# Diagonal blocks of a score tile: four VectorE copies a chunk, or four DMAs

### Which function is being tuned?

```python
# q, k, v, a_re, a_im: (4, 8, 768, 48)
mag = np.sqrt(a_re * a_re + a_im * a_im)
scale = np.minimum(mag, 0.999) / (mag + 1e-06)
a_re_n, a_im_n = (a_re * scale, a_im * scale)
for t in range(S):
    new_re = ar * S_re - ai * S_im
    new_im = ar * S_im + ai * S_re
    S_re, S_im = (new_re + kv, new_im)          # kv = outer(k[t], v[t])
    y[:, :, t] = np.einsum('bhd,bhde->bhe', q[:, :, t], S_re)
x = y as (3072, 384)
x = np.maximum(x @ w_in, 0) ** 2 @ w_out        # d_ff 2048
g = x @ w_gate                                  # d_ff 1536
out = (g / (1 + np.exp(-g)) * (x @ w_val)) @ w_out2
```

### What does the change do?

From chunk 4 on the four copies are made by four DMAs of the sync engine, issued between the load of queries and keys for chunk n+2 and the transfer of the phase. They signal a semaphore of their own, 16 for each DMA, for which `select_near` of the next chunk and `outputs` wait. VectorE's function `own_quarters` stays in the source, and nothing calls it any more.

```diff
+        s_own = sem("s_owned")
...
+            def own_quarters(n):
+                sp.wait_ge(ev["sel"], NB * n)
+                sp.wait_ge(ev["pY"], n - 1)
+                for q in range(NQ):
+                    sp.dma_start(AT[quarter(q), :, quarter(q)], near_sb[quarter(q), :, :]).then_inc(s_own, 16)
...
                 if n + 2 <= NC:
                     load_qk((n + 1) // CPB, (n + 1) % CPB, n + 2)
+                if n > EARLY:
+                    own_quarters(n)
                 if n + 2 <= NC:
                     carry_phase(n + 1)
...
             def select_near(n):
 
                 dve.wait_ge(ev["pN"], n)
-                dve.wait_ge(ev["own"], NQ * (n - 1))
+                dve.wait_ge(ev["own"], NQ * min(n - 1, EARLY))
+                dve.wait_ge(s_own, 16 * NQ * max(n - 1 - EARLY, 0))
...
                 select_near(n)
                 if nxt:
                     wrap(n + 1)
-                own_quarters(n)
                 if nxt:
                     scale_qk(n + 1)
...
             def outputs(n):
 
-                pe.wait_ge(ev["own"], NQ * n)
+                pe.wait_ge(ev["own"], NQ * min(n, EARLY))
+                pe.wait_ge(s_own, 16 * NQ * max(n - EARLY, 0))
                 pe.wait_ge(ev["far"], 6 * n)
```

### What does the profiler show before the change?

How to read it: one execution, slowest core, us unless ns; L and a number is a source line. 1 busy time by engine, 2 the same in 40 slices (tenths; PEclk the granted TensorE clock), 3 DMA queues, 4 the chain that set the end, 5 groups by cost and what they waited for, 6 DMA issues and landing times.

```text
span 1173.1 us, 24563 instructions
## 1 busy us (share of the span) xinstructions
PE 1094.3 (93%) x9864; PEld 993.5 (85%) x9864; DVE 674.6 (58%) x1015; ACT 663.5 (57%) x1334; POOL 282.1 (24%) x301
## 2 busy tenths in 40 slices
PE   3548889999999999999999999999999999999998
PEld 2338788899999899988999998898888888888887
DVE  5867988898897988888987012442222222122222
ACT  6777898898888888888875445422212112112211
POOL 2003333444444434443444453000000000000000
PEclk8766999999999999999999999999999999999999
DMA  3422222122221221221120132300000000000000
GB/s 131 136 84 69 68 63 67 44 74 63 63 64 54 62 63 45 73 65 54 61 63 22 41 122 94 109 27 28 28 1 27 27 27 27 1 28 1 27 1 27
DMA packets 42896, 62.54 MB, mean 53 GB/s; under 512 B 3872, under 2 KB 36256, under 8 KB 42400
## 3 DMA queue, kind: packets, MB, share of 16 engines
q1 hardware_dynamic: 42784, 60.97, 16.6%
HBM read 46.77 MB, written 14.16 MB: 52 GB/s over the span
## 4 chain that ended last, share of the span: by engine, by line
PE 70%; ACT 11%; DVE 10%; issue 6%; DMA 2%; SPq 0%; POOL 0%; DVEq 0%; POOLq 0%; ACTq 0%
PE bank L1540 8%; PE bank L1541 8%; PE bank L1539 8%; PE bank L1563 4%; PE bank L1559 4%; PE bank L1561 4%; PE bank L1443 4%; PE bank L1445 4%; PE bank L1444 4%; PE bank L1463 4%; PE bank L1467 3%; PE bank L1465 3%; ACT L647 2%; PE bank L1364 2%; PE bank L1308 1%
## 5 line engine op out<-in xcount | busy, mean ns | idle before, releaser
L1259 DVE TENSOR_TENSOR prod<-bank,silu 128x512 f32<-128x512 f32 x72 | 49.8, 691 | 291.5 <-PE bank L1541 282.3
L554 POOL CAST ghi<-rg 128x384 fp32r<-128x384 f32 (+1 forms) x144 | 100.4, 697 | 395.4 <-ACT rg L746 395.1
L898 ACT ACTIVATE silu<-bank 128x512 f32<-128x512 f32 x60 | 35.9, 598 | 269.6 <-PE bank L1541 269.6
L556 POOL TENSOR_TENSOR glo<-rg,ghi 128x384 fp32r<-128x384 f32 (+1 forms) x144 | 173.0, 1201 | 11.5
L1443 PE MATMUL bank<-xhi,win_hi 128*128 128x384 f32 (+1 forms) x432 | 142.3, 329 | 9.5 <-DVE xlo L1137 6.8
L1463 PE MATMUL bank<-ghi,wout_hi 128*128 128x384 f32 (+1 forms) x432 | 139.6, 323 | 1.8 <-POOL glo L556 0.8
L1445 PE MATMUL bank<-xhi,win_lo 128*128 128x384 f32 (+1 forms) x432 | 138.5, 321 | 0.0
L1444 PE MATMUL bank<-xlo,win_hi 128*128 128x384 f32 (+1 forms) x432 | 138.3, 320 | 0.0
L1467 PE MATMUL bank<-ghi,wout_lo 128*128 128x384 f32 (+1 forms) x432 | 137.7, 319 | 0.0
L1465 PE MATMUL bank<-glo,wout_hi 128*128 128x384 f32 (+1 forms) x432 | 137.5, 318 | 0.0
L743 ACT ACTIVATE rg<-bank 128x384 f32<-128x384 f32 (+1 forms) x144 | 65.1, 452 | 66.4 <-PE bank L1445 65.3
(11 more groups left out here) (150 smaller groups left out, 2588.1 us busy)
## 6 DMA issues: line engine op xcount, KB each, us to landing
gates_sb<-in_gates SPq DMA_DIRECT2D x48, 192.0 KB, 2.5
qk_sb<-in_qk SPq DMA_DIRECT2D x24, 384.0 KB, 3.0
v_sb<-in_v SPq DMA_DIRECT2D x24, 192.0 KB, 2.5
xT_scratch<-yT SPq DMA_DIRECT2D x48, 96.0 KB, 2.0
x<-y1T_scratch SPq DMA_DIRECT2D x6, 768.0 KB, 4.8
out<-o_sb SPq DMA_DIRECT2D x5, 768.0 KB, 3.5
xin<-xT_scratch SPq DMA_DIRECT2D x6, 576.0 KB, 4.1
y1T_scratch<-y1s SPq DMA_DIRECT2D x6, 576.0 KB, 3.7
```

Of the source, the lines that this page charges most:

```text
L554: pool.tensor_copy(ghi[:, g, 0:t], rg[:, j % 2, 0:t]).then_inc(mlp1["hi"], 1)
L556: pool.tensor_tensor(glo[:, g, 0:t], rg[:, j % 2, 0:t], ghi[:, g, 0:t].bitcast(F32), ALU.subtract)\
```

### How long did it take before?

| | before |
|---|---|
| time, median of 3 | 1174.24 us (1172.27 to 1174.45) |
| profiled execution, its time / its span | 1175.07 us / 1173.1 us |
| TensorE (PE) busy | 1094.3 us (93%) |
| VectorE (DVE) busy | 674.6 us (58%) |
| ScalarE (ACT) busy | 663.5 us (57%) |
| GpSimd (POOL) busy | 282.1 us (24%) |
| 120 to 655 us of the span: PE busy / DVE busy | 512.84 us / 460.44 us |
| the copies of `own_quarters` on VectorE | 84, median 286 ns |

### Faster or slower?

The kernel now needs 0.97% more time.

The changed kernel takes 1185.33 us (median of 10 runs, 1179.18 to 1190.63) against 1174.13 us of the kernel before (10 runs, 1172.27 to 1175.53). The ratio is 1.0097, 95% interval 1.0075 to 1.0119: 11.2 us slower. Its runs also spread wider, over 11 us against 3 us. The profiled execution took 1190.63 us (span 1188.5 us), the slowest of the ten and 5.3 us above their median, so its trace shows more loss than the median run had.

What follows compares the result with a forecast made beforehand. The prediction took TensorE as the bound: 34 us of waits for late DMAs, less up to 10 us of catching up and a few us from freed VectorE, on 1174.13 us, gave 1200 us, range 1173 to 1228.

Steps and rivals of the forecast that it cites:

- Direction and mechanism: Sync engine, each chunk: four DMAs issued behind the load of queries and keys land after the outputs' old start; slower 0.77.
- The landing time: Last DMA lands near 418.3 us, 1.1 us after outputs' old start (2.7 in a third of chunks); 34 us in all.
- VectorE's copies: On VectorE: four copies a chunk removed, 2.11 us in the chunk shown, about 35 to 40 us in 21 chunks.
- VectorE with 2.1 us in hand: VectorE runs 2.1 us earlier, so the load of queries and keys is issued at 412.6 us, not 414.70.
- What comes back: A few us from earlier scaled queries before the outputs; up to 10 us where stalls let ScalarE and VectorE catch up.
- The other side: Small pieces land before 417 us and earlier scaled queries and key products shorten TensorE's waits: about 1169 us; faster 0.11.

### Why was the prediction wrong?

The main cause of the slowdown: the matmuls of the outputs wait for the last of the four DMAs. In the changed kernel 18.4 us of idle time stand ahead of them, 2.6 us before. With only the four DMAs moved ahead of the load of queries and keys, the kernel took 1167.79 us in place of 1185.33 us. The prediction had 1200 us, 26 us more than before; it came to 11 us.

- **Direction and mechanism** (the DMAs leave behind the load of queries and keys and land after the outputs could start): right. Moving them up took the loss away; moving them back behind one more small transfer, which holds the sync engine 0.57 us, raised the time to 1199.72 us.
- **The landing time**, the step that failed: the prediction charged each of the 1,024 small pieces 43 ns, the mean of larger packets in the kernel before, let them drain for 2.7 us after the load's data, and so had the last one land 5.7 us after the load's issue. That was 1.1 us after the outputs' old start, or 2.7 us in the chunks with less matmul work, 34 us in all. Measured, the pieces took some 13 ns each, so the DMA engines mostly kept pace with the issues. Each issue takes 0.65 us (2.58 for four; the prediction took 0.41), and in chunk 15, the chunk of the earlier trace rows, the last landed 1.33 us after its issue ended, 4.3 us after the load's issue. The wait there was 0.33 us in place of 1.1. A third of the chunks waited 1.2 to 1.9 us in most cases in place of 2.7. Another third, which the prediction had not set apart, did not wait: their outputs come 4.7 us after the load's issue, where those of chunk 15 could have started after 4.1. The idle time ahead of the outputs was 18.4 us in place of 34, in the slowest of ten runs.
- **VectorE's copies** (2.11 us in chunk 15, "35 to 40 us" in 21 chunks): chunk 15 has one of the longest sets. The 84 copies were busy for 32.5 us, 387 ns each, and VectorE's busy time fell by 31.4 us.
- **VectorE with 2.1 us in hand**: in chunk 15 the load of queries and keys left 1.55 us earlier, counted from the near scores (415.83 to 424.27 us, against 404.71 to 414.70 before), not 2.1. That goes the other way and is small.
- **What comes back** (a few us from VectorE, up to 10 us with the catching up): the size fits, the path was another, so the fit is in part luck. With copies and DMAs both left out the kernel took 1167.06 us, 6.7 us less than before. There ScalarE no longer waited for VectorE (5.6 us before) and TensorE hardly for ScalarE's eviction of the outputs (4.6 us before, 0.3 after); that these waits are the path is read from the traces and not tested by itself. The prediction had looked for the gain ahead of the outputs, where chunk 15 had none.
- **The clock**: not in the prediction. Behind four of the waits, of 1.93 to 4.13 us, the granted clock fell to half, from 2.4 to 1.2 GHz, for some 3.4 us or more, which costs up to 1.7 us each, and up to 2.4 us for the first. The kernel before has one such fall behind a wait.
- **The other side** (small pieces go faster and land in time, 1169 us): its first half came true and the time did not, since the place of the issue alone makes them late. Issued first, they gave 1167.79 us.

The sum as measured: 6.7 us won by freeing VectorE (1173.72 to 1167.06), and 18.3 us lost by the late landing with the clock falls it brings (1167.06 to 1185.33), 11.6 us slower by these medians. The traces agree over a stretch without the start-up. From the outputs of chunk 7 to those of chunk 22 took 393.0 us with neither copies nor DMAs and 407.4 us in the changed kernel, 14.4 us more. The waits for the DMAs in it are 11.4 us, and TensorE's busy time is 3.4 us longer (388.2 against 384.8), as two clock falls of up to 1.7 us each would make it. Copies on VectorE with the same DMAs into a spare tile took 1173.37 us against 1173.72 before, so the transfers' load by itself has no measurable part in it.

Two statements of the Trainium skill bear on this. "DMA: Bandwidth & Descriptors", section "Why small descriptors are slow (HBM only)", says that transfers inside SBUF don't suffer the penalty of small pieces. The packet times here don't bear that out for each byte: 1,088 packets of at most 128 bytes moved 0.13 MB in 14.3 us of engine time, 9 GB/s for each DMA engine, against 16 GB/s for the larger packets of the earlier trace rows (0.39 MB in 23.9 us). The measurement decides, though the kernel's time did not suffer. The section "Rules for kernel authors" of that page advises to issue a DMA early and wait on its semaphore late; the kernel with the DMAs moved up agrees, 1167.79 against 1185.33 us for nothing but the place of the issue.

### What carries over to other kernels?

When a copy moves from a compute engine to a DMA, add up the path from its input to its reader: the waits that stand ahead of it in the issuing engine's order, the serial issues, the landing of the last. Here the last landed mostly 1.3 us past its issue, and putting four issues ahead of one load turned a loss of 11 us into a gain of 6. A distance that repeats from chunk to chunk, such as the 1.41 us from the end of the last issue to the outputs, points to the releaser of a wait that the profile only calls "issue".

Time taken off an engine that seems to have slack can still pay, here 6.7 of some 31 us: look at who waits for its later instructions, and who waits for those.

### What did the runs show of the hardware?

- Four DMAs of 32 KB in 128-byte pieces took 0.65 us each to issue, and in most chunks the last landed 1.3 us after its issue ended (2.5 and 3.0 us in two chunks of the changed kernel, up to 3.2 us with the copies back and the DMAs into a spare tile). With the DMAs moved ahead of the load, the window from 405.7 to 408.2 us holds 1,088 packets at 35.8% of sixteen engines' 2.5 us, 13 ns each (1,024 pieces and 64 packets of 4 bytes):

```profile
DMA packets 1088, 0.13 MB, mean 53 GB/s; under 512 B 1088, under 2 KB 1088, under 8 KB 1088
...
q1 hardware_dynamic: 1088, 0.13, 35.8%
```

- TensorE's granted clock is not bound to one length of wait. In the changed kernel it fell behind 1.93 us and not behind 1.78 us. With the four DMAs issued behind the phase's transfer it fell behind 2.43 us (chunk 8, the first line) and not behind 2.45 us (chunk 14, the second). In chunk 4 it fell behind 1.98 us in the kernel before, and not behind 1.97 us with the copies back and the DMAs into a spare tile. What decides it isn't shown:

```profile
239.85:246.85 7.00, 7.00 (x106) 0.76 0.19 44
406.07:413.07 7.00, 7.00 (x115) 1.00 0.21 58
```
